# Making the scan's output transposed, two heads side by side in the columns of the PE array, and turning it back

**Profile.** The page is one execution under the profiler, slowest core; times in us unless marked ns, Lnnn a source line. Parts: engine busy times, 40 slices in busy tenths (PEclk is TensorE's granted clock), DMA queues, the critical chain, the costliest instruction groups (busy, mean ns, idle before and its releaser), DMA issues.

```text
span 651.2 us, 9679 instructions
## 1 busy us (share of the span) xinstructions
PE 525.5 (81%) x3765; PEld 518.5 (80%) x3765; DVE 403.3 (62%) x695; ACT 261.5 (40%) x507; POOL 64.4 (10%) x85
## 2 busy tenths in 40 slices
PE   0049404139999995499999999999999999999995
PEld 0039404138999994499999999999999999999995
DVE  5799999997775775488968887565024313512320
ACT  2842126279211113166657667455025203502310
POOL 2000000000000000311671002111100010010001
PEclk9999997659999997599999999999999999999998
DMA  8990000114822301657799863511000010000000
GB/s 327 319 178 1 1 1 1 72 72 168 262 58 75 91 28 31 209 166 241 249 231 312 264 237 143 194 50 37 25 12 1 1 37 0 2 25 12 1 13 25
DMA packets 55500, 67.92 MB, mean 104 GB/s; under 512 B 27424, under 2 KB 44832, under 8 KB 54944
## 3 DMA queue, kind: packets, MB, share of 16 engines
q1 hardware_dynamic: 49280, 56.28, 28.6%
q0 software_dynamic: 3072, 7.89, 3.7%
q10 hardware_dynamic: 3104, 3.16, 1.4%
HBM read 53.14 MB, written 14.17 MB: 103 GB/s over the span
## 4 chain that ended last, share of the span: by engine, by line
PE 69%; DVE 5%; DMA 3%; ACT 1%; issue 1%; SPq 0%; POOLq 0%; DVEq 0%; ACTq 0%; POOL 0%
PE bank L1509 31%; PE bank L1595 12%; PE bank L1553 8%; PE bank L1381 3%; PE bank L1442 3%; PE bank L1415 3%; PE bank L1444 3%; PE bank L1314 3%; DMA S<-in_moe_w_dram 2%; PE bank L1427 1%; DMA arena<-x_scratch,src_i 1%; DVE arena L907 1%; PE bank L1518 1%; PE bank L1528 1%; ACT W L700 1%
## 5 line engine op out<-in xcount | busy, mean ns | idle before, releaser
L1290 DVE TENSOR_TENSOR HF<-arena,bank 128x384 f32<-128x384 f32 x48 | 26.6, 553 | 91.2 <-PE bank L1509 86.7
L1509 PE MATMUL bank<-XNT,WG 128*128 128x384 f32 x432 | 82.9, 335 | 0.0
L1509 PE MATMUL bank<-XNT,WV 128*128 128x384 f32 x432 | 82.6, 334 | 0.0
L791 ACT ACTIVATE arena<-bank 128x384 f32<-128x384 f32 x48 | 23.6, 492 | 134.6 <-PE bank L1509 134.6
L1314 PE MATMUL bank<-ident,arena 128*96 128x128 f32 x192 | 28.5, 323 | 58.5 <-DVE arena L896 58.5
L1509 PEld LDWEIGHTS bank<-XNT,WV 128*128 128x128 f32 x432 | 75.6, 188 | 0.0
L1595 PE MATMUL bank<-WO,HT 128*128 128x384 f32 x432 | 75.5, 334 | 0.0
L1509 PEld LDWEIGHTS bank<-XNT,WG 128*128 128x128 f32 x432 | 75.5, 188 | 0.0
L1595 PEld LDWEIGHTS bank<-WO,HT 128*128 128x128 f32 x432 | 74.9, 188 | 0.0
L1509 PE MATMUL bank<-XDT,W 128*128 128x256 f32 x576 | 73.0, 288 | 2.0 <-DVE XDT L1168 1.3
L1314 PEld LDWEIGHTS bank<-ident,arena 128*96 128x96 f32 x192 | 26.7, 153 | 60.0 <-DVE arena L896 32.8
(11 more groups left out here) (182 smaller groups left out, 846.8 us busy)
## 6 DMA issues: line engine op xcount, KB each, us to landing
S<-in_moe_w_dram SPq DMA_DIRECT2D x32, 768.0 KB, 6.6
kh_scratch<-arena SPq DMA_DIRECT2D x4, 1152.0 KB, 4.2
arena<-kh_scratch SPq DMA_DIRECT2D x6, 576.0 KB, 4.9
y_scratch<-arena ACTq DMA_DIRECT2D x16, 192.0 KB, 5.6
arena<-in_a_re_dram SPq DMA_DIRECT2D x4, 576.0 KB, 7.4
arena<-in_a_im_dram SPq DMA_DIRECT2D x4, 576.0 KB, 8.6
arena<-in_q_dram SPq DMA_DIRECT2D x4, 576.0 KB, 13.5
arena<-in_k_dram SPq DMA_DIRECT2D x4, 576.0 KB, 17.1
```

The lines of the kernel that those rows point to most:

```text
L791: act.activation(SG[:, f % 2, :], bank[2 + f % 2][:, 0:TB], ACT.Silu)\
L1290: dve.tensor_tensor(HF[:, f % 2, :], SG[:, f % 2, :], bank[4 + f % 2][:, 0:TB], ALU.mult)\
L1509: last = pe.matmul(to, l, r, start=(n == 0), stop=(n == len(steps) - 1))
```

**Starting point.**

- time, median of 3 runs: 652.4 us (652.18 to 652.99)
- the profiled execution: 652.98 us, span 651.2 us
- busy in the span: PE / PEld / DVE / ACT: 81% / 80% / 62% / 40%
- one chunk, 197.6 to 209.3 us: PE / DVE / ACT busy: 11.70 / 7.92 / 2.13 us of 11.70 us
- chain that ended last, page: L1442 / L1415 / L1444: 3% / 3% / 3% of the span
- granted TensorE clock in the chunk loop: 1.00

**Reference program.**

```python
for t in range(S):                       # q, k, v, a_re, a_im: (2, 8, 768, 48)
    ar, ai = (a_re_n[:, :, t, :, None], a_im_n[:, :, t, :, None])
    new_re = ar * S_re - ai * S_im
    new_im = ar * S_im + ai * S_re
    kv = np.einsum('bhd,bhe->bhde', k[:, :, t], v[:, :, t])
    S_re, S_im = (new_re + kv, new_im)
    y[:, :, t] = np.einsum('bhd,bhde->bhe', q[:, :, t], S_re)
...
x = np.ascontiguousarray(attn_out.transpose(0, 2, 1, 3)).reshape(B * S, H * D)   # (1536, 384)
logits = x @ w_gate                      # 8 experts
expert_idx = np.argmax(logits, axis=1)
```

**Patch.** y is made transposed: the values (or the state), 56 columns wide, become the weights, and the scores (or the turned queries), 96 columns, are streamed. The heads of a pair write to the partitions 0 to 55 and 64 to 119 of bank 5 + b, in the same columns, the four pairs of a batch entry side by side. ScalarE copies this whole to YT (128 x 384), TensorE turns it back by four plain transposes into bank 0 (rows, during the next chunk, one batch entry ahead of the next chunk's scores and one behind them), and ScalarE copies the rows out (rows_out) while VectorE sums the logit parts from bank 0. Two matmuls by zeros clean the banks once, ahead of the loop. YT lies where the second weights of the first expert were fetched, so this fetch comes after the loop. The list of semaphore names, also changed, is left out here.

```diff
@@ -174,6 +174,7 @@
         SJ = region(9728, BH, DW, parts=R)
         XS = region(10624, 2, DM, parts=C)
         logit = region(13184, NX, E, parts=C)
+        YT = region(29184, B, H // 2, C)
 
         EG = P // BH
         EW = D // EG
@@ -357,15 +358,16 @@
             fetch_ks(1)
             for half in range(2):
                 fetch_w1(0, half)
-            for half in range(2):
-                fetch_w2(0, half)
 
             for c in range(NC):
                 if 2 <= c + 1 < NC - 1:
                     fetch_ks(c + 1)
                 for b in range(B):
-                    sp.wait_ge(s["y_evac"], B * c + b + 1)
+                    sp.wait_ge(s["x_evac"], B * c + b + 1)
                     sp.dma_start(x_c[b, c], XS[:, b, :]).then_inc(x_store[b], 16)
+            sp.wait_ge(s["y_turned"], B * NC)
+            for half in range(2):
+                fetch_w2(0, half)
 
 
             sp.wait_ge(s["onehot_ready"], 1)
@@ -641,6 +643,15 @@
             def sx_half(b, half):
                 return SXR[0:R, half, b * H * DW:(b + 1) * H * DW]
 
+            def rows_out(c, b):
+
+                act.wait_ge(s["y_turned"], B * c + b + 1)
+                if c >= 1:
+                    act.wait_ge(x_store[b], 16 * c)
+                act.activation(XS[:, b, :].rearrange("p (n d) -> p n d", n=H),
+                               bank[0][0:C, :].rearrange("p (n d) -> p n d", n=H)[:, :, 0:D],
+                               ACT.Copy).then_inc(s["x_evac"], 1)
+
             for c in range(NC):
                 if c < NC - 1:
                     for b in range(B):
@@ -649,13 +660,17 @@
                             act.wait_ge(s["swapped"], B * (c - 1) + b + 1)
                         act.activation(sx_half(b, 0), SX[:, b * H:(b + 1) * H].rearrange("r n d -> r (n d)"),
                                        ACT.Copy).then_inc(s["sx_high"], 1)
+                if c >= 1:
+                    for b in range(B):
+                        rows_out(c - 1, b)
                 for b in range(B):
                     act.wait_ge(s["y_done"], B * c + b + 1)
                     if c >= 1:
-                        act.wait_ge(x_store[b], 16 * c)
-                    act.activation(XS[:, b, :].rearrange("p (n d) -> p n d", n=H),
-                                   bank[5 + b][0:C, 0:H * DW].rearrange("p (n d) -> p n d", n=H)[:, :, 0:D],
-                                   ACT.Copy).then_inc(s["y_evac"], 1)
+                        act.wait_ge(s["y_turned"], B * (c - 1) + b + 1)
+                    act.activation(YT[:, b].rearrange("p m t -> p (m t)"), bank[5 + b][:, 0:H // 2 * C], ACT.Copy)\
+                       .then_inc(s["y_evac"], 1)
+            for b in range(B):
+                rows_out(NC - 1, b)
 
 
             for b in range(B):
@@ -962,11 +977,11 @@
                                       causal[:].unsqueeze(1).broadcast_to([C, TG, C]), ALU.mult)\
                        .then_inc(s["sc_masked"], 1)
 
-            def scores_of(c):
-
-                for b in range(B):
-                    dve.wait_ge(s["y_evac"], B * c + b + 1)
-                    parts = bank[5 + b][0:C, 0:H * DW].rearrange("p (n d) -> p d n", n=H)[:, D:DW, :]
+            def scores_of(c, batches=range(B)):
+
+                for b in batches:
+                    dve.wait_ge(s["x_evac"], B * c + b + 1)
+                    parts = bank[0][0:C, :].rearrange("p (n d) -> p d n", n=H)[:, D:DW, :]
                     dve.tensor_reduce(logit[:, b * NC + c, :], parts, AX, ALU.add).then_inc(s["tile_scored"], 1)
 
             dve.wait_ge(s["ends_evac"], 2)
@@ -991,7 +1006,7 @@
                     if c + 1 < NC:
                         masks(c + 1, [0])
                     if c >= 1:
-                        scores_of(c - 1)
+                        scores_of(c - 1, [0])
                     for b in range(B):
                         dve.wait_ge(s["sx_high"], B * c + b + 1)
                         bs = slice(b * H * DW, (b + 1) * H * DW)
@@ -1000,6 +1015,7 @@
                     link(dve.tensor_tensor(SA, SX, A1c[:, :, c:c + 1].broadcast_to([R, BH, DW]), ALU.mult))
                 if 1 <= c < NC - 1:
                     masks(c + 1, range(1, HG))
+                    scores_of(c - 1, [1])
                 if c < NC - 1:
                     for b in range(B):
                         hb = slice(b * H, (b + 1) * H)
@@ -1339,6 +1355,9 @@
                 if g >= 1:
                     v_scores(g - 1)
             v_scores(NV // TG - 1)
+            for b in range(B):
+                pe.matmul(bank[5 + b][:, 0:H // 2 * C], ident[:], zeros[:, 0:H // 2 * C], start=True, stop=True)\
+                  .then_inc(s["y_cleaned"], 1)
 
             for g in range(NG):
                 if g == 0:
@@ -1396,6 +1415,16 @@
                     last = pe.matmul(bank[7][0:C, c0:c0 + E], XT[:, m, :], wgate[:, m, :],
                                      start=(m == 0), stop=(m == KM - 1))
                 last.then_inc(scored, 1)
+
+            def rows(c, b):
+
+                pe.wait_ge(s["y_evac"], B * c + b + 1)
+                if B * c + b >= 1:
+                    pe.wait_ge(s["x_evac"], B * c + b)
+                    pe.wait_ge(s["tile_scored"], B * c + b)
+                for m in range(H // 2):
+                    last = pe.transpose(bank[0][0:C, m * P:(m + 1) * P], YT[:, b, m, :], ident[:])
+                last.then_inc(s["y_turned"], 1)
 
             pe.wait_ge(s["k_evac"], NG - LATE)
             pe.wait_ge(s["k_evac_late"], LATE)
@@ -1415,9 +1444,13 @@
                             last = pe.matmul(bank[3 + b][0:R, h * DW:(h + 1) * DW], KS[:, c % 2, n, :],
                                              VVc[:, n, c, :], start=True, stop=True)
                         last.then_inc(s["sums_done"], 1)
+                if c >= 1:
+                    rows(c - 1, 0)
                 if c + 1 < NC:
                     for g in range(HG):
                         group(c + 1, g)
+                if c >= 1:
+                    rows(c - 1, 1)
                 if c < NC - 1:
                     for b in range(B):
                         pe.wait_ge(s["sx_split"], B * c + b + 1)
@@ -1435,14 +1468,18 @@
                     if c == 0 and b == 1:
                         pe.wait_ge(s["ends_evac"], 2)
                     if c >= 1:
-                        pe.wait_ge(s["tile_scored"], B * (c - 1) + b + 1)
-                    for h in range(H):
-                        n = b * H + h
-                        y = bank[5 + b][0:C, h * DW:(h + 1) * DW]
-                        last = pe.matmul(y, PR[:, c % 2, n, :], VVc[:, n, c, :], start=True, stop=(c == 0))
+                        pe.wait_ge(s["y_evac"], B * (c - 1) + b + 1)
+                    for m in range(H // 2):
+                        ys = [bank[5 + b][k * P // 2:k * P // 2 + DW, m * C:(m + 1) * C] for k in range(2)]
+                        ns = [b * H + 2 * m + k for k in range(2)]
+                        for y, n in zip(ys, ns):
+                            last = pe.matmul(y, VVc[:, n, c, :], PR[:, c % 2, n, :], start=True, stop=(c == 0))
                         if c >= 1:
-                            last = pe.matmul(y, QTc[:, n, c, :], ST[:, c % 2, n, :], start=False, stop=True)
+                            for y, n in zip(ys, ns):
+                                last = pe.matmul(y, ST[:, c % 2, n, :], QTc[:, n, c, :], start=False, stop=True)
                     last.then_inc(s["y_done"], 1)
+            for b in range(B):
+                rows(NC - 1, b)
 
 
             pe.wait_ge(s["safe_ready"], 1)
```

More of the change, by code:

```diff
@@ L267, in gated_scan_moe_glu_kernel @@
             kh_stored kh_stored_last ks_turned ks_evac sc_done sc_masked sums_done statex_ready sx_high sx_split swapped states_ready
-            y_done y_evac tile_scored
+            y_cleaned y_done y_evac y_turned x_evac tile_scored
             general_in general_sqrt general_sq general_out general_stored general_prep
```

**After the run.** Slower: a run takes 3.2% more time than it did.

| | before | after |
|---|---|---|
| time, median | 652.38 us (652.18 to 652.99, 4 runs) | 674.04 us (668.20 to 678.06, 4 runs) |
| ratio, 95% interval | | 1.0321 (1.0246 to 1.0396) |
| the profiled execution, its span | 652.98 us, 651.2 us | 678.06 us, 676.3 us |
| one chunk in the middle of the loop | 11.70 us | 17.1 us |

The change makes the kernel 3.2% slower, and the times spread over 10 us where those of before lie within 1 us. In kernels whose times spread so widely, single executions over 1.5% above the fastest are left out of the ratios.

What follows compares the result with a forecast made beforehand. TensorE was taken to bound the chunk loop, the state recurrence close behind. Seven chunks saving 9.8 us, plus the last chunk's 2.4 saved less 1.8 added, gave 652.4 - 10.4 = 642 us, range 638.5 to 657.

Steps and rivals of the forecast that it cites:

- TensorE's own work: Chunk loop: first limit, TensorE needs about 10.2 us a chunk after the change, against 11.70 us before.
- the state recurrence through VectorE: Chunk loop: second limit, 8.9 us plus about 0.5 us waiting for turned rows and the first sums; chunk ends at 10.2 to 10.4 us.
- the moved fetch of the expert weights: After the loop: the later weight fetch lands during routing, before it is needed; no cost was counted.
- Heads in the two column halves: y in each chunk: matmuls in separate halves mostly overlap, 5.41 us becomes some 3.0 us, saving 2.4 us.
- the exchange of operands: y matmuls: streaming 56 or 96 columns costs 85 to 86 ns an instruction, so exchanging operands costs no streaming time.
- The turns: Each chunk: eight added transposes at 109 ns, 0.87 us; in the last chunk two turns of 0.43 us.
- The rival named in the forecast: y: float32 matmuls in the two halves do not overlap, y stays 5.4 us, about 661 us; slower given 0.29.
- the end of the loop: Last chunk: saves 2.4 us in y, but turning and copying rows one batch entry after the other adds some 1.8 us.
- The seven chunks ahead of the last: Chunk loop: seven chunks save about 1.4 us each, 9.8 us together.

**Why the prediction was wrong.**

**What was measured.** 674.0 us instead of 652.4, where 642 was forecast. The main cause is that a DMA fetch of the next chunk's weights was pushed late behind a store on the same queue, and that TensorE, idle for about 2.1 us before it landed, then ran 9 us at half its clock. Five times per execution this happens. With nothing changed but the place of the fetch, ahead of the stores, the same kernel took 644.0 us; it is called the mended kernel below. With the fetch late but the pauses filled by useless matmuls the kernel took 656.8 us at full clock. The account from 652.4 us: 8.4 us gained by the change itself, then 30.1 us lost. Of these the halved clock costs 17 to 19 us (17.2 us came back with the filled pauses), and the five pauses the rest, 11 to 13 us (a chunk at full clock took 12.3 us with the late fetch and 10.05 us in the mended kernel).

**The step that failed.** The forecast named two limits of a chunk, TensorE's own work and the state recurrence through VectorE, and took 10.2 to 10.4 us as the larger of them. A third was left out: the chain turn, copy, store, fetch, sums, which the change had closed into a loop. The row copy moved from the end of its own chunk into the next one; the store waits for the copy; the fetch stands behind the store on SyncE's queue. Of the DMAs only the moved fetch of the expert weights was looked at, which costs nothing for the half that could be tested (644.1 us with it early or late). In the trace of before, the fetch left SyncE 10.8 us before its sums began, and needs about 5. The change left it 2.5 us before the end of y, where the sums would have begun. At full clock the new chain takes 12.3 us a chunk, above the 11.7 us of before already.

**What was not foreseen at all** is that the pause costs more than itself. The granted clock was 1.00 up to the pause and 0.50 for 8.9 us behind it; the 32 instructions of the sums took 5.37 us instead of 2.85 us, and a chunk 17.1 us instead of 12.3. The Trainium skill, on the page "TensorE: Matmul & The Clock Gate", section "HAM oscillation — how this bites in real kernels", describes such an up and down driven by waits for DMA; this trace agrees, with 0.50 after each of the five waits.

**What was right.** Heads in the two column halves do overlap: y fell from 5.41 to 2.78 us a chunk (3.0 us was forecast). The forecast put the exchange of operands at nothing, and that was right too. With the same instructions ordered one half after the other, an instruction took 82 ns inside a half, against 85 ns before the change and 43 ns with the halves alternating. The page "TensorE: Matmul & The Clock Gate" of the Trainium skill, section "Part 3: Packing small matmuls — row/col tiling", states that several small matmuls placed in different tiles of the array run concurrently; these float32 matmuls, each in one column half, agree. The turns cost 0.44 us per four, as forecast, and the mended kernel's chunk of 10.05 us is near the forecast 10.2 to 10.4 us.

**The rival named in the forecast** had the sign and the wrong mechanism. It said that the halves would not overlap and gave 661 us. They did. Had they not, the price was about right: the kernel with its fetch in time and one half after the other took 656.6 us, and as the halves still met three times a chunk there, at 0.84 us, seven chunks without any overlap come to about 662 us (an estimate).

**A term mis-sized: the end of the loop.** The forecast gave the last chunk a net gain of 0.6 us (2.4 saved, 1.8 added). From the end of y of chunk 6 to the last logit sum the mended kernel took about 7.8 us, where the kernel before took 6.2 us, so 1.6 us were lost: there are no sums or scores in that chunk to hide the turns of two chunks, which share one bank and go in single file. With banks of their own for the last rows the loop ended 1.8 us earlier and the kernel took 642.4 us, the lowest median measured. That the mended kernel came near the forecast 642 us is in part luck. The seven chunks ahead of the last gained about 11 us, not 9.8, which made up for more than half of the error at the end.

**What to carry to other kernels.**

When a change delays a result, follow each consumer of it onto its queue, and ask what stands behind that consumer: a DMA queue issues in the order of its program, so a late store delays the unrelated load behind it. Put prefetches ahead of the stores whose data come late, or on another queue; both cured this kernel at once. And when TensorE's work shrinks, look at what it used to hide: a pause of 2 us cost another 3.4 to 4.8 us in the clock here (chunks of 15.7 to 17.1 us against 12.3 us), so that even useless work in the pause pays.

**What the runs showed of the hardware.**

- Two float32 matmuls of 96 rows and 56 columns, in different column halves, run at once: 64 instructions in 2.78 us, 43 ns each, against 82 ns for those that follow each other in one half and 85 ns with 96-column weights and a 56-column stream.
- A pause of about 2.1 us on TensorE, after full load at 1.00, was followed by 8.9 us at a granted clock of 0.50, though TensorE was busy all through them. In a second execution the clock fell only in the midst of the sums after the first wait (3.96 us instead of 2.85 or 5.37). The same pause filled with matmuls left the clock at 1.00.
- A load that lands just as it is wanted came with an uncertain time: the kernel before with a late fetch ran from 652.1 to 666.9 us in 12 executions, where its unaltered form stayed within 651.3 to 654.1 us in 17. That the long ones held pauses is not shown.
